# Block products of the expert layers' first matmul: 20 products for four chunks by two tiles in place of 22, y summed in PSUM over both halves of an expert, and sums of weights kept in DRAM

### What does this kernel compute?

```python
def reference(**kwargs):
    attn_out = _attn_ref(**attn_kwargs)                 # q, k, v: (4, 8, 768, 48)
    x = attn_out.transpose(0, 2, 1, 3).reshape(B * S, H * D)   # (3072, 384)
    x = _moe_ref(x=x, **moe_kwargs)
    return _moe2_ref(x=x, **moe2_kwargs)

def _moe_ref(x, w_gate, w1, w2):                        # (3072,384), (384,8), (8,384,1024), (8,1024,384)
    ...                                                 # P: gate weights, normalised by rows and columns 8 times
    for e in range(E):
        h = np.maximum(x @ w1[e], 0.0)
        ye = h @ w2[e]
        out += P[:, e:e + 1] * ye
    return out

def _moe2_ref(x, w_in, w_out):                          # (384, 2048), (2048, 384)
    h = x @ w_in
    g = h * np.cos(h)
    return g @ w_out
```

### What does the change do?

- A unit computes all eight cells of h (four chunks by two tiles) at once from 20 block products, as 19 steps in turn in two PSUM banks (`PRODUCTS`; one step has two products). The combination takes 9 copies on ScalarE and 15 sums on VectorE, some of SBUF with SBUF. A bank is written by every second step; a step waits until the step two before it has been read.
- The weights' operands are 20 blocks of 128 x 128: two of the 12 raw blocks are not operands, and 18 sums are made on GpSimd for each unit of the first pair, stored to DRAM (`save_up`, 1.25 MB a unit) and loaded ready-made for the second and third pair (`load_saved`).
- x has 16 forms (13 sums) in place of 9 (4 sums). For the first pair they are made before the first unit; those of the second and third pair are made in the pair before, and part of them goes through DRAM. The accumulators of the tiles that are not in work lie in DRAM.
- The y of both halves of an expert is summed in the PSUM banks, so that `weigh_y` and `add_y` run once per expert and pair, and not per half.
- GpSimd's order in a unit of the first pair: the 18 sums of the next unit, the low parts of this unit's `w2`, three adds to the accumulator (first half only), the low parts of the next unit's operands after their store, three adds (first half only).
- The last layer takes the tiles in another order (`TILE_AT`). The weights' blocks are reordered on the host.

The diff, cut to the unit of each engine and the constants (the functions taken out are those shown above):

```diff
--- before.py
+++ after.py
...
@@ -71,17 +71,44 @@
...
-B11, B21, B31, T1, B22, B32, T2, T3, T4 = range(9)
-UP_CHUNKS = W_FORMS * WB // TILE
+ALL_EXPERTS = PAIRS * (N_EXP - 1)
+BLOCKS = 20
+F0, A42, F2, F3, F4, A22, F6, A41, A33, F8, F9, A32, F11, F12, F13, F14, A12, A13, A11, F18 = range(BLOCKS)
+A21, A23, A31, A43 = F2, F6, F9, F18
+RAW_GROUPS = ((A42, 2), (A22, 4), (F9, 2), (A12, 4))
+BLOCK_SUMS = 18
+UP_CHUNKS = BLOCKS * P // TILE
 DOWN_CHUNKS = CH * D_MODEL // TILE
-FIRST_IN_X, ALL_IN_Z, SECOND_IN_X, SEVENTH_IN_Z, ALL_IN_X, LAST_IN_X, LAST_IN_Z = range(1, 8)
-STATES = LAST_IN_Z
-FIRST_KEPT, SECOND_KEPT, SEVENTH_KEPT = range(1, 4)
-KEPT = SEVENTH_KEPT
+FORMS = 16
+X0, X1, X2, X3, X4, X5, X6, X12, X32, X8, X10, X11, X21, X14, X15, X18 = range(FORMS)
+E11, E21, E31, E12, E22, E32 = range(6)
+FORM_SUMS = 13
+PRODUCTS = (((F0, X0),), ((A42, X1),), ((F2, X2),), ((F3, X3),), ((F4, X4),), ((A22, X5),), ((F6, X6),),
+            ((A41, X12), (A33, X32)), ((F8, X8),), ((F9, X12),), ((A32, X10),), ((F11, X11),), ((F12, X32),),
+            ((F13, X21),), ((F14, X14),), ((A12, X15),), ((A13, X6),), ((A11, X2),), ((F18, X18),))
+ANEW = (0, 1, 3, 4, 7, 10, 12, 17)
+PARTS_UP = len(PRODUCTS)
+COPIES, SUMS, CELLS = 9, 15, 8
+COPIED_OF = {0: 1, 1: 2, 2: 3, 3: 4, 7: 5, 8: 6, 9: 7, 13: 8, 14: 9}
+SUMMED_OF = {4: 1, 5: 2, 6: 3, 10: 7, 11: 8, 12: 9, 15: 11, 16: 12, 17: 14, 18: 15}
+CELL_AT = ((1, 1), (2, 1), (3, 1), (1, 0), (0, 1), (0, 0), (2, 0), (3, 0))
+HI_OF = (1, 3, 4, 2, 5, 6, 7, 8)
+THIRDS = (1, 1, 1, 2, 1, 1, 1, 2, 1, 1, 1, 1, 2, 1, 1, 2, 1, 2, 1)
+SPARE = 6
+OWN = ((6, 7, 9, 8, 0, 1, 2, 3, 4, 5, 18, 10, 20, 11, 19, 21),)
+FREE = (tuple(range(12, 18)), OWN[0][10:])
+OWN += (FREE[0] + OWN[0][:10],)
+OWN += (FREE[1] + OWN[1][:10],)
+FIRST_ORDER = (X0, X1, X3, X4, X5, X6, X8, X10, X2, X12, X32, X11, X21, X14, X15, X18)
+EARLY_FORMS = 8
+LATER_ORDER = (X0, X1, X2, X6, X12, X8, X10, X11, X32, X21, X18, X14, X15)
+POOL_FORMS = (X3, X4, X5)
+LATE_FORMS = ((X6, X12, X8, X10, X11), (X18, X14, X15), (X21, X32))
+TILE_AT = (4, 5, 2, 3, 0, 1)
 STAGED = 2
 AHEAD = NG // 2
...
@@ -335,26 +376,54 @@
...
+    def wait_cell_used(engine, x, half, c):
+        if half == 1 and c == 4:
+            engine.wait_ge(mo["y_out"], 6 * x + DC)
+        elif half == 1 and c == CELLS - 1:
+            engine.wait_ge(mo["y_out"], 6 * x + 2 * DC)
         else:
...
         def load_up(p, buf):
...
+            at = 0
+            for first, n in RAW_GROUPS:
+                sp.dma_start(uraw[buf][:, first * P:(first + n) * P], wcat[p, :, at:at + n * P]).then_inc(mo["up_loaded"], 16)
+                at += n * P
+        def save_up(u, buf):
+            sp.wait_ge(mo["w_chain"], BLOCK_SUMS * (u + 1))
+            sp.dma_start(wdram[u], uraw[buf][:, :]).then_inc(mo["saved"], 16)
+        def load_saved(p, buf):
+            sp.dma_start(uraw[buf][:, :], wdram[p - 2]).then_inc(mo["up_loaded"], 16)
...
@@ -508,55 +608,113 @@
...
+        def unit(i, e, half):
+            u, x = unit_of(i, e, half), expert_of(i, e)
+            following, buf = 2 * e + half + 1, (u + 1) % 2
+            if following == PASSES1:
+                following = 2
+            opens, closes = e == 1, e == N_EXP - 1
+            if u > 0:
+                sp.wait_ge(mo["up_parts"], PARTS_UP * u)
+                if u + 1 < UNITS:
+                    load_up(following, buf)
+                elif u + 1 < ALL_UNITS:
+                    load_saved(following, buf)
+            if opens and half == 0:
+                if i + 1 < PAIRS:
+                    for n in range(6):
+                        load_element(i + 1, n)
...
+                spread(i, 0, 1)
...
+                    sp.wait_ge(mo["y_weighed"], 6 * x - 3)
+                    spread(i, e, 1)
+                if u + 1 < UNITS:
+                    save_up(u + 1, buf)
+                if x > 0:
+                    sp.wait_ge(mo["y_out"], 6 * x)
+            else:
+                if u + 1 < UNITS:
+                    save_up(u + 1, buf)
+                if opens and i > 0:
+                    sp.wait_ge(mo["y_added"], 6 * x + DC)
+                    store_acc(pair_tile(i - 1, 0), NT - 2)
+                    sp.wait_ge(mo["acc_stored"], 64 + 32 * i)
+                    for k in range(2):
+                        sp.dma_start(x_of(NT - 2 + k), adram[pair_tile(i, k)]).then_inc(mo["acc_loaded"], 16)
+                if opens and i + 1 < PAIRS:
+                    for n, k in enumerate((X8, X10, X6, X11, X14, X15)):
+                        sp.wait_ge(mo["x_chain"], FORM_SUMS * (i + 1) + n + 1)
+                        store_form(i + 1, k, n)
+                wait_cell_used(sp, x, 0, CELLS - 1)
+            sp.wait_ge(mo["down_hi"], DOWN_CHUNKS * u + 1)
+            if u + 1 < ALL_UNITS:
+                load_down(following, buf)
+            else:
+                for part in range(2):
+                    load_w(PASSES1, part)
+            if half == 0:
...
@@ -959,82 +1117,78 @@
...
+        def wait_read(u, p):
+            if p in COPIED_OF:
+                pe.wait_ge(mo["copied"], COPIES * u + COPIED_OF[p])
+            else:
+                pe.wait_ge(mo["summed"], SUMS * u + SUMMED_OF[p])
...
+        def third(x, half, n, opening=False):
+            c, d = divmod(n, DC)
+            u = 2 * x + half
+            j, k = CELL_AT[c]
+            if d == 0:
+                pe.wait_ge(mo["cell_lo"], CELLS * u + c + 1)
+                if c < 2:
+                    pe.wait_ge(mo["down_lo"], DOWN_CHUNKS * u + c + 2)
+            first = half == 0 and c in (0, CH - 1)
+            last = half == 1 and c in (CH, CELLS - 1)
+            if first and opening:
+                pe.wait_ge(s["y_evac"], 6 + 2 * NT * DC)
+                if c == CH - 1:
+                    pe.wait_ge(s["pt_read"], 2)
+            elif first:
+                pe.wait_ge(mo["y_weighed"], 6 * (x - 1) + (0 if k == 1 else DC) + d + 1)
+            y = yps[k][d][:, :]
+            w_h = dhi[half][:, j * D_MODEL + d * P:j * D_MODEL + (d + 1) * P]
+            w_l = dlo[half][:, j * D_MODEL + d * P:j * D_MODEL + (d + 1) * P]
+            pe.matmul(y, w_h, hhi[:, c % CH, :], start=first, stop=False)
+            pe.matmul(y, w_h, hlo[:, c % CH, :], start=False, stop=False)
+            mm = pe.matmul(y, w_l, hhi[:, c % CH, :], start=False, stop=last)
+            if last:
+                mm.then_inc(mo["y_out"], 1)
+            elif d == DC - 1:
+                mm.then_inc(mo["used"], 1)
+        def unit(i, e, half, new_forms=False, opening=False, left=None):
+            u, x = unit_of(i, e, half), expert_of(i, e)
+            done, known = 0, []
+            for p in range(PARTS_UP):
+                bank = hps[(p + half) % 2]
+                if left is not None and p < 2:
+                    pe.wait_ge(s["h_split"], p + 1 + 2 * NT * CH)
+                elif p < 2:
+                    wait_read(u - 1, p + PARTS_UP - 2)
                 else:
...
@@ -1475,82 +1645,87 @@
...
+        def keep(u, p, to, bank):
+            act.wait_ge(mo["up_parts"], PARTS_UP * u + p + 1)
+            act.activation(to, bank[:, :], ACT.Copy).then_inc(mo["copied"], 1)
+        def relu_of(u, x, half, c, count, opening=False):
+            act.wait_ge(mo["summed"], SUMS * u + count)
+            if opening and c < CH:
+                act.wait_ge(s["y_done"], 3 + 2 * NT * DC)
             else:
...
+                wait_ring(act, x, half, c)
+            act.activation(hhi[:, c % CH, :], cell_sum[c], ACT.Relu).then_inc(mo["cell_hi"], 1)
+        def unit(i, e, half, opening=False, after_switch=False, before_switch=False, ending=False, x2=False):
+            u, x = unit_of(i, e, half), expert_of(i, e)
+            banks = (hps[half], hps[1 - half])
+            saved = i > 0 or before_switch
+            if opening:
+                act.wait_ge(mo["x_chain"], FORM_SUMS)
+                act.wait_ge(s["h_split"], 2 + 2 * NT * CH)
+            else:
+                act.wait_ge(mo["cell_lo"], CELLS * u - 3)
+            keep(u, 0, t22, banks[0])
+            keep(u, 1, t42, banks[1])
+            if not opening:
+                act.wait_ge(mo["cell_lo"], CELLS * u)
+            keep(u, 2, t41, banks[0])
+            if after_switch:
+                late_hi(i, X32, 2)
+                late_hi(i, X21, 2)
+            keep(u, 3, t21, banks[1])
+            if not opening:
                 for chunk in range(DOWN_CHUNKS):
                     down_hi(u, half, chunk)
...
+            if after_switch:
+                late_hi(i, X18, 1)
+                late_hi(i, X14, 1)
+                late_hi(i, X15, 1)
+            if before_switch:
+                act.wait_ge(mo["x_chain"], FORM_SUMS * (i + 2))
+                for k in range(SPARE):
+                    split_form(i + 1, k)
+            if x2:
+                for t in range(2):
+                    x2_hi(t)
+            keep(u, 7, c7, banks[1])
+            keep(u, 8, t31, banks[0])
```

(220 more changed lines are left out.)

649 lines of the change are left out of this document (278 added, 371 removed).

### Where does the old version spend its time?

How to read it: one execution, slowest core, us unless ns; L and a number is a source line. 1 busy time by engine, 2 the same in 40 slices (tenths; PEclk the granted TensorE clock), 3 DMA queues, 4 the chain that set the end, 5 groups by cost and what they waited for, 6 DMA issues and landing times.

```text
span 2185.0 us, 40999 instructions
## 1 busy us (share of the span) xinstructions
PE 2121.3 (97%) x15633; PEld 1750.0 (80%) x15633; DVE 1275.0 (58%) x1992; ACT 1004.3 (46%) x1712; POOL 1084.7 (50%) x878
## 2 busy tenths in 40 slices
PE   7888999999999999999999999999999999999999
PEld 6767778878888888788888887888888878888887
DVE  8888825455444454564445444544544458777777
ACT  4555443234434343353434343444434447666665
POOL 1000010457877787787778778877877750000000
PEclk7699999999999999999999999999999999999999
DMA  5434434132112221321222122122211210000001
GB/s 142 112 86 107 119 95 161 66 94 65 55 45 67 61 59 53 106 53 44 67 60 60 53 67 60 51 64 67 53 55 65 53 58 15 15 14 15 0 15 72
DMA packets 72280, 140.35 MB, mean 64 GB/s; under 512 B 7264, under 2 KB 47520, under 8 KB 72160
## 3 DMA queue, kind: packets, MB, share of 16 engines
q1 hardware_dynamic: 72160, 138.65, 22.5%
HBM read 120.43 MB, written 13.47 MB: 61 GB/s over the span
## 4 chain that ended last, share of the span: by engine, by line
PE 89%; DVE 7%; issue 2%; ACT 1%; DMA 1%; SPq 0%; DVEq 0%; ACTq 0%
PE h L968 5%; PE h L969 5%; PE h L970 5%; PE p_h L968 4%; PE p_h L969 4%; PE p_h L970 4%; PE cy_y_y L1032 3%; PE cy_y_y L1031 3%; PE cy_y_y L1033 3%; PE am_y L1032 3%; PE am_y L1033 3%; PE am_y L1031 3%; PE h L887 2%; PE h L888 2%; PE h L889 2%; PE p_h L887 2%
## 5 line engine op out<-in xcount | busy, mean ns | idle before, releaser
L1659 POOL TENSOR_TENSOR acc<-acc,py 128x512 f32<-128x512 f32 x252 | 338.3, 1370 | 44.2 <-DVE py L2082 43.0
L1479 ACT ACTIVATE hhi<-sums 128x512 fp32r<-128x512 f32 x252 | 159.1, 632 | 372.1 <-PE cy_y_y L1033 180.4
L1648 POOL TENSOR_TENSOR ulo<-uraw,uhi 128x512 fp32r<-128x512 f32 x210 | 310.4, 1507 | 6.9 <-ACT uhi L1436 6.9
L2071 DVE SCALAR_TENSOR_TENSOR hlo<-sums,hhi 128x512 fp32r<-128x512 f32 x252 | 241.8, 960 | 114.1 <-ACT hhi L1479 114.1
L1479 ACT ACTIVATE hhi<-h 128x512 fp32r<-128x512 f32 x84 | 50.4, 600 | 401.6 <-PE h L970 401.6
L1626 POOL TENSOR_TENSOR wlo<-stage,whi (+1 forms) x30 | 38.5, 1296 | 358.3 <-ACT whi L1279 352.9
L2071 DVE SCALAR_TENSOR_TENSOR hlo<-h,hhi 128x512 fp32r<-128x512 f32 x84 | 58.0, 691 | 265.4 <-ACT hhi L1479 265.4
L968 PE MATMUL h<-xhi,uhi 128*128 128x512 f32 x504 | 197.2, 391 | 6.6 <-DVE hlo L2071 5.7
L970 PE MATMUL h<-xhi,ulo 128*128 128x512 f32 x504 | 196.6, 390 | 0.0
L969 PE MATMUL h<-xlo,uhi 128*128 128x512 f32 x504 | 196.6, 390 | 0.0
L1676 POOL TENSOR_TENSOR uraw<-uraw 128x256 f32<-128x256 f32 x42 | 31.9, 759 | 322.2 <-DMA uraw<-wcat 322.2
(11 more groups left out here) (345 smaller groups left out, 5441.9 us busy)
## 6 DMA issues: line engine op xcount, KB each, us to landing
uraw<-wcat SPq DMA_DIRECT2D x42, 768.0 KB, 4.3
draw<-wcat SPq DMA_DIRECT2D x42, 768.0 KB, 4.3
pb<-p_scratch SPq DMA_DIRECT2D x48, 256.0 KB, 6.6
kq<-kqt SPq DMA_DIRECT2D x48, 192.0 KB, 3.5
stage<-wcat SPq DMA_DIRECT2D x10, 768.0 KB, 4.5
v<-vrow SPq DMA_DIRECT2D x24, 192.0 KB, 4.0
kb<-krow SPq DMA_DIRECT2D x24, 192.0 KB, 3.8
acc<-yT SPq DMA_DIRECT2D x144, 32.0 KB, 2.4
```

Source lines behind the costliest of these rows:

```text
L1479: act.activation(hhi[:, cell, :], came, ACT.Relu).then_inc(mo[name], 1)
L1648: pool.tensor_tensor(ulo[buf][:, c], uraw[buf][:, c], uhi[buf][:, c].bitcast(F32), ALU.subtract).then_inc(mo["up_lo"], 1)
L1659: pool.tensor_tensor(y, y, py[:, d, :], ALU.add).then_inc(mo["y_added"], 1)
L2071: dve.scalar_tensor_tensor(out=hlo[:, cell, :], in0=came, scalar=0.0, in1=hhi[:, cell, :].bitcast(F32), op0=ALU.max, op1=ALU.subtract).the ...
```

### How fast was the old version?

| | before |
|---|---|
| median of 3 runs | 2181.84 us (2180.67 to 2182.02) |
| the profiled execution | 2187.01 us, span 2185.0 us |
| PE busy | 2121.3 us (97%), 15633 matmuls |
| PEld (weight loads) busy | 1750.0 us (80%) |
| DVE busy | 1275.0 us (58%) |
| ACT busy | 1004.3 us (46%) |
| POOL busy | 1084.7 us (50%) |
| mean granted TensorE clock | 0.98 |

### What was predicted before the run?

It took TensorE to bound the kernel where the change acts: 2181.8 - 57.1 + 7 (GpSimd) + 12 (VectorE) + 2 (change of pairs) = 2146 us. It predicted 2145 us, between 2124 and 2174.

### Faster or slower?

The kernel now needs 0.77% more time.

The kernel became slower: 2198.19 us (2196.0 to 2199.91) against 2181.3 us, a ratio of 1.0077 with a 95% interval of 1.0059 to 1.0094. The profiled executions stand closer, 2196.0 us with a span of 2194.3 us against 2187.01 us with a span of 2185.0 us (the one that the earlier trace rows are from), so the traces account for 9.3 us of the 16.9 us between the medians.

A forecast was written before the change was run, and what follows sets the result against it.

The forecast's parts named there:

- The saving on TensorE: Six matmuls fewer in each of 42 units, 252 in all, save 57.1 us on the path that sets the end.
- what VectorE's operations with both operands in SBUF cost TensorE: In all 42 units, low parts and SBUF sums at 0.96 us each; late bank reads cost 0.3 us a unit, 12 us.
- VectorE's total: VectorE's work in a unit rises to about 21 us of 29.9.
- The change of pairs: More forms to split cost nothing in TensorE's time that it could price; a guess of 2 us.
- GpSimd's cycle in the first pair: 18 block sums ahead of w2's low parts take 9.5 us; cycle 29.9 us, no slack, 7 us allowed over 14 units.
- The way it had named to the slower side: 128-column sums at 0.75 us make GpSimd's cycle 6 us too long in 14 units, about 2225 us; slower overall: 0.10.

### Why was the prediction wrong?

The prediction was 2145 us, faster; the kernel takes 2198.2 us, 16.9 us slower than before. The prediction let 21 of the 57.1 us saved come back (7 for GpSimd's block sums, 12 for VectorE, 2 for the changes of pair); 60.9 us did inside the units. A unit below is one half of one expert on one pair of tiles: 42 units, numbered 0 to 41, 14 to a pair; what a unit lost is its time over that of the kernel before less its six matmuls. A form is a sum of blocks of x, a cell is a block of h, and the low part is the remainder that the split into fp32r leaves.

- **The saving on TensorE: right.** 252 fewer matmuls at 0.2267 us are 57.1 us. The 20 quiet units (16 to 25 and 30 to 39) take 30.15 us each, where 132 x 0.2267 = 29.92.
- **The main cause of the outcome: the work around the matmuls took 60.9 us back inside the units, 53 us of it in two places.** Some 30 us (11.7 in units 1 and 2, 18.4 in units 3 to 11) are lost in the first pair, where GpSimd makes the 18 block sums of every unit; 23 us are lost in the eight units around the two changes of pair, where VectorE makes 13 form sums and 13 low parts at each change. With the block sums cut to 16 columns the kernel took 2175.9 us, with the forms of later pairs left out 2170.2 us, with both 2142.7 us: 55.5 us less than 2198.2. In the traces the two edits together bring the units from 1347.5 to 1294.2 us, where 1286.6 were due. That 2142.7 stands close to the predicted 2145 is chance, as the two edits leave out work that the kernel before had to do as well. Over what was due, 6.4 us stay in units 1 and 2 even so and 8.3 us in units 3 to 11.
- **The step that failed first: what VectorE's operations with both operands in SBUF cost TensorE.** The prediction took 0.96 us for each, the mean of a group in the trace of the kernel before, and allowed 12 us, 0.3 us a unit. That mean was a mixture, and the trace before showed it: of its 252 low parts, the 48 with GpSimd idle took 0.67 to 0.69 us, those beside its operations of 512 columns up to 1.71. In the units after the change such an operation takes 0.69 us while GpSimd is idle (all of 87 low parts, 26 and 31 sums in the trace) and about 1.77 us where it falls fully beside GpSimd operations of 512 columns; with an operand in PSUM it takes 0.67 to 0.69 us either way. VectorE's total was near (put at 21 us a unit, about 20 in the quiet units and 23 in the first pair, from its busy shares of 67% and 71%); where the long ones fall was what counted. Three of them in a row stand on the way to the first cell, for which TensorE waits. In the quiet units GpSimd has finished its low parts of w2 by then; in the first pair the block sums stand ahead of them and push them exactly there, in units 3 to 11 the three operations take 4.1 to 5.2 us in place of 3.2, and TensorE waits up to 1.4 us at the first cell. The allowance was near in the 20 quiet units (0.22 us each) and far too small in units 3 to 11 (2.0 us each).
- **That it is the time at which GpSimd works, and not how much VectorE has to do:** VectorE has the same operations in the quiet units of the second pair (30.15 us). With nothing but GpSimd's low parts of w2 put ahead of the block sums in the second half of each expert, the odd units of the first pair fell from between 31.4 and 31.7 to 30.4 us in the one execution made, and the even ones stayed; unit 1 took 7.2 us more, and the kernel as a whole 2194.8 us. With the sums made in the later pairs too, the quiet units 17 to 25 and 31 to 39 rose from 30.15 to between 31.3 and 33.3 us and the kernel to 2266.8 us. Added traffic is no cause: that last kernel moved 14.7 MB less and was 68.6 us slower, and the one with the block sums cut short moved 7.3 MB more and was 22.3 us faster.
- **What the Trainium skill says of it** ("SBUF — State Buffer", "SBUF: two separate sides"): VectorE and GpSimd share one pair of SBUF ports, a lock that the operation which started first holds to its end, and a VectorE operation with two SBUF inputs needs it against a GpSimd operation that reads SBUF. The trace agrees: 0.69 us plus most of a GpSimd operation of 1.27 us makes 1.77, beside sums of 0.46 us it is up to 0.95, and an operation with a PSUM operand is not touched.
- **The change of pairs: the prediction guessed 2 us, measured are 23.** Form sums and low parts are in VectorE's order ahead of the reading of a bank and of the first cell. At both changes TensorE stood for 4.6 us behind five low parts that took 6.2 us: three beside GpSimd's own low parts of forms at 1.63 to 1.78 us, two at 0.68. So about 3.1 of the 6.2 us are the same overlap with GpSimd as in the first pair (an estimate from these rows; no run left out GpSimd's part alone). With the later pairs' forms left out on every engine the eight units took 247.8 us and not 275.0, 27.2 us less, which is more than the 23.0 they had lost: at the two changes the kernel before had itself lost 7.0 and 5.5 us, in units 14 and 28. The prediction said that it could not price this step, though 26 operations on an engine already put at 21 of 29.9 us could have been.
- **GpSimd's cycle in the first pair: near.** 18 sums were put at 9.5 us (18 at 0.4 us and five times 0.5 us are 9.7); they take 8.2 us (625.54 to 633.7). TensorE waited for GpSimd itself for 5.8 us, in units 1 and 2 only, against an allowance of 7 us over 14 units. In unit 2 (4.9 us of it) the blocks come late: the queue issues the gate weights' spread, which follows GpSimd's product by the first gate weights, at 515.54 us and the blocks only at 520.17. With that product cut short beside the block sums and the forms of later pairs, the wait fell from 6.1 to 3.7 us and the units as a whole gained nothing (1294.7 us and 1294.2), so the cause of the rest is open.
- **The way it had named to the slower side** (128-column sums at 0.75 us, about 2225 us) did not happen: such a sum takes 0.46 us. The kernel became slower by VectorE's operations in the first pair and by the changes of pair.
- **A wait costs more than itself.** After TensorE had stood for 4.6 us, the granted clock was 0.50, the lower of its two levels, for over 4 us, and the matmuls came 0.43 us apart and not 0.2267. There were 76 such steps in the units after and 29 before, 15.1 and 5.8 us over the full rate. This is inside the losses above, and was in no term of the sum:

```profile
916.60:921.00 4.40, 4.40 (x10) 3.47 (x11) 3.04 (x5) 1.96 (x5) 0.00 (x0) 0.50 0.86 328
```

- **Outside the units** the prediction had nothing. The profile shows 5.5 us there, and a wait of 3.7 us for VectorE while it makes the first form sums, which the kernel before does not have; but kernels with the same code ahead of the units began them up to 5.7 us apart. The other 7.6 us between the medians (16.9, where the spans differ by 9.3) are not explained by the one trace of each kernel.

### What carries over to other kernels?

Do not price a VectorE operation with two SBUF operands by the mean of its group, nor read a row of several as so much each: split the group by what GpSimd does at that moment, and then ask where a change puts GpSimd's work in time. Where a change saves matmuls in a kernel bound by TensorE, look first for the longest run of VectorE work that the change places ahead of the reading of a PSUM bank; here 23 of the 57 us saved went at such places. Price the rare parts (first unit, change of pair) as well: eight of 42 units lost 23 us, twenty quiet ones 4.5 us.

### What did the runs show of the hardware?

- A VectorE operation of 128 x 512 float32 with both operands in SBUF: 0.69 us alone, about 1.77 us (at most 1.82) beside GpSimd operations of 512 columns, up to 0.95 us beside those of 128 columns. With one operand in PSUM: 0.67 to 0.69 us in all cases.
- The other side pays too: three low parts of w2 on GpSimd took 3.78 us beside one such VectorE operation at their end and 4.67 us beside three.
- GpSimd sums of 128 x 128: 0.46 us each, 18 in 8.2 us, their dependences included; cut to 16 columns, 0.22 us and 3.9 us (581.10 to 584.97), so with an eighth of the columns about half of the time stays.
